# Gathering the first tokens of the last stage by a count of their own, and weighing them on GpSimd

## What was changed

The first four token tiles are gathered once a count `nfirst_i` of y tiles is stored, worked out from the routing for these tokens alone. Their gathers also wait for the low part of the last x tile. GpSimd then weighs and adds them, after all eight gathers, and VectorE no longer does so for these four. The missing tiles wait for nothing on TensorE and add nothing to the count of stored tiles. During the last expert two pieces of weights a tile are due instead of one. The small tables of weights and counts are made later on VectorE, two transposed tiles go to two PSUM buffers, and 28 warming transposes stand behind the first two tiles in place of 34 and twice 14.

```diff
gb_first = [gb[0][:], gb[1][:], g_more[2][:], g_more[3][:]]
+
+        def x2_psum(second):
+            return C_ps[:].rearrange("p (k c) -> p k c", k=DK) if second else X2_ps[:]
...
                 pool.wait_ge(xT_landed[j], 16 * ((T + 1 - j) // 2))
+            pool.wait_ge(xTL_ready, T)
             pool.wait_ge(y_filled, 16)
-            pool.wait_ge(r_stores, 2)
-            for j in range(2):
-
-                n_stored = pool.value_load(nstored_i[0:1, j:j + 1], min_val=16 * (NE // 2), max_val=16 * (T // 2 + 1))
-                pool.wait_ge(y_stored[j], n_stored)
-                apart()
+            pool.wait_ge(r_stores, 4)
+            pool.wait_ge(wt_ready, 1)
+
+            def stored(counts, lowest):
+                for j in range(2):
+                    n = pool.value_load(counts[0:1, j:j + 1], min_val=lowest, max_val=16 * (T // 2 + 1))
+                    pool.wait_ge(y_stored[j], n)
+                    apart()
+
+            stored(nfirst_i, 16 * (NE // 2 - 1))
             for u in range(GT):
                                             ).then_inc((g_landed + g_first)[u], 16)
+            for u in range(GT):
+                a, b = ga_first[u], gb_first[u]
+                pool.wait_ge((g_landed + g_first)[u], 32)
+                pool.tensor_scalar(b, b, wt[:, 1, u:u + 1], None, ALU.mult).then_inc(ab_weighed, 1)
+                pool.tensor_scalar(a, a, wt[:, 0, u:u + 1], None, ALU.mult).then_inc(ab_weighed, 1)
+                pool.wait_ge(ab_weighed, 2 * u + 2)
+                pool.tensor_tensor(a, a, b, ALU.add).then_inc(x2_ready, 1)
+            stored(nstored_i, 16 * (NE // 2))
...
                 with act.Else():
-                    act.wait_ge(y_stored[j], 16 * r)
-                    act.sem_inc(y_stored[j], 16)
                     act.sem_inc(y_ready, 1)
...
                     act.wait_ge(a_done, F2K * (g - 1))
-                act.copy(x2TH[j][:, :, n * P:(n + 1) * P], X2_ps[:]).then_inc(x2TH_ready, 1)
+                act.copy(x2TH[j][:, :, n * P:(n + 1) * P], x2_psum(first and g == 0 and n % 2)).then_inc(x2TH_ready, 1)
...
             step(dve.tensor_reduce(et[:, 0:T], cmpT[0][:, 0:T], axis=AX.X, op=ALU.add))
+            step(ts(first_i[:, 0], inc[:, :, GT - 1], float(P - 1), None, ALU.add))
+            step(ts(first_i[:, 1], first_i[:, 0], 7, None, ALU.arith_shift_right))
+            step(ts(small[:, 3], first_i[:, 1], 0.0, None, ALU.max))
+            step(tt(small[:, 4], small[:, 3], tstart, ALU.add))
+            step(dve.tensor_reduce(small[:, 5, 0:1], small[:, 4], axis=AX.X, op=ALU.max))
             dve.wait_ge(r_table, 1)
...
             step(ts(cmpT[1][:], cmpT[0][:], -1.0, 0.0, ALU.add, ALU.max))
+            last_expert = cmpT[1][:, :, NE - 1:NE]
+            step(ts(last_expert, last_expert, 2.0, None, ALU.mult))
             step(ts(cmpT[2][:], cmpT[1][:], float(EP), None, ALU.min))
...
             x_join(2, 1, 0)
-            for j in range(2):
-                step(ts(pairs_i[:, j, 0:1], ntiles_i[:], float(1 - j), None, ALU.add))
-                step(ts(pairs_i[:, j, 1:2], pairs_i[:, j, 0:1], 1, None, ALU.arith_shift_right))
-                ts(nstored_i[:, j:j + 1], pairs_i[:, j, 1:2], 4, None, ALU.logical_shift_left).then_inc(r_stores, 1)
-            dve.wait_ge(r_a2, 1)
-            step(ts(m_s[:, 6], m_s[:, 5], 1.0, 1e-9, ALU.add, ALU.add))
-            step(dve.reciprocal(wt[:, 0], m_s[:, 6]))
-            step(tt(wt[:, 1], wt[:, 0], m_s[:, 5], ALU.mult))
             second_planes(0, True)
...
             h_join(1)
+            for r, (count, to) in enumerate(((small[:, 5, 0:1], nfirst_i), (ntiles_i[:], nstored_i))):
+                for j in range(2):
+                    pair = pairs_i[:, 2 * r + j]
+                    step(ts(pair[:, 0:1], count, float(1 - j), None, ALU.add))
+                    step(ts(pair[:, 1:2], pair[:, 0:1], 1, None, ALU.arith_shift_right))
+                    ts(to[:, j:j + 1], pair[:, 1:2], 4, None, ALU.logical_shift_left).then_inc(r_stores, 1)
+            dve.wait_ge(r_a2, 1)
+            step(ts(m_s[:, 6], m_s[:, 5], 1.0, 1e-9, ALU.add, ALU.add))
+            step(dve.reciprocal(wt[:, 0], m_s[:, 6]))
+            tt(wt[:, 1], wt[:, 0], m_s[:, 5], ALU.mult).then_inc(wt_ready, 1)
             with dve.Fori(0, (T - 5) // 2) as i:
...
                 dve.tensor_scalar(b, b, wt[:, 1, bass.ds(u, 1)], None, ALU.mult).then_inc(gb_scaled, 1)
-                dve.wait_ge(gb_scaled, u + 1)
+                dve.wait_ge(gb_scaled, u + 1 - GT)
                 dve.scalar_tensor_tensor(out=a, in0=a, scalar=wt[:, 0, bass.ds(u, 1)], in1=b,
-            def x2T_low(g, n, j):
+            def x2T_low(g, n, j, first=False):
                 dve.wait_ge(x2TH_ready, GT * g + n + 1)
                 at = slice(n * P, (n + 1) * P)
-                dve.tensor_tensor(x2TL[j][:, :, at], X2_ps[:], x2TH[j][:, :, at].bitcast(F32),
+                dve.tensor_tensor(x2TL[j][:, :, at], x2_psum(first and n % 2), x2TH[j][:, :, at].bitcast(F32),
                                   ALU.subtract).then_inc(x2TL_ready, 1)
...
-            dve.wait_ge(tiles_done, T + 1)
-            for u in range(GT):
-                combine(u, (g_landed + g_first)[u], 32, ga_first[u], gb_first[u])
-                if u == 1:
-                    x2T_low(0, 0, 0)
-                    x2T_low(0, 1, 0)
-                    split_rest(POOL_CH, POOL_CH + 1)
-            x2T_low(0, 2, 0)
-            x2T_low(0, 3, 0)
+            dve.wait_ge(hTL_ready, T)
+            x2T_low(0, 0, 0, True)
+            x2T_low(0, 1, 0, True)
+            dve.wait_ge(l1_done, T)
+            split_rest(POOL_CH, POOL_CH + 1)
+            x2T_low(0, 2, 0, True)
+            x2T_low(0, 3, 0, True)
             group(0, 0)
...
                 with pe.Else():
-                    pe.wait_ge(h_first, t)
-                    pe.wait_ge(h_second, t)
-                    tr(H_ps[:, 0:P], ident[:], ident[:]).then_inc(l1_half, 1)
-                    tr(H_ps[:, F // 2:F // 2 + P], ident[:], ident[:]).then_inc(l1_done, 1)
+                    tr(W_ps[:, 0, 0:P], ident[:], ident[:]).then_inc(l1_half, 1)
+                    tr(W_ps[:, 0, 0:P], ident[:], ident[:]).then_inc(l1_done, 1)
                 with pe.Else():
-                    pe.wait_ge(y_ready, t - 1)
-                    tr(Y_ps[j][:, 0:P], ident[:], ident[:]).then_inc(tiles_done, 1)
+                    tr(W_ps[:, 0, 0:P], ident[:], ident[:]).then_inc(tiles_done, 1)
...
                 pe.wait_ge(x2_ready, u + 1)
-                if not (first and n == 0):
+                if not first:
                     pe.wait_ge(x2TL_ready, u)
+                elif n >= 2:
+                    pe.wait_ge(x2TL_ready, n - 1)
                 if after_out:
                 for k in range(DK):
-                    last = tr(X2_ps[:, k, :], rows[:, k * P:(k + 1) * P], ident[:])
+                    last = tr(x2_psum(first and n % 2)[:, k, :], rows[:, k * P:(k + 1) * P], ident[:])
                 last.then_inc(x2_T, 1)
...
                 half = GT // 2
-                keep_warm(C_ps[:, 0:P], 34)
                 for n in range(half):
                     x2_t(0, n, first=True)
-                    keep_warm(C_ps[:, 0:P], 14)
+                keep_warm(W_ps[:, 0, 0:P], 28)
                 pe.wait_ge(w_split, POOL_CH)
```

More of the change, by code:

```diff
@@ L114, in build @@
         nstored_i = sb("nstored_i", [P, 2], I32)
+        nfirst_i = sb("nfirst_i", [P, 2], I32)
         wready_i = sb("wready_i", [P, T], I32)
@@ L120, in build @@
         small_i = hm[1][:, 256:272].bitcast(I32).rearrange("p (r e) -> p r e", e=NE)
-        pairs_i = hm[1][:, 272:276].bitcast(I32).rearrange("p (r e) -> p r e", e=2)
+        pairs_i = hm[1][:, 272:280].bitcast(I32).rearrange("p (r e) -> p r e", e=2)
+        first_i = hm[1][:, 280:296].bitcast(I32).rearrange("p (r e) -> p r e", e=NE)
         ix = [sb(f"ix{i}", [P, 1], I32) for i in range(2)]
         iy = [sb(f"iy{i}", [P, TOPK], I32) for i in range(2)]
-        sb("to_row_80", [P, 8])
         sc = ExitStack()
@@ L163, in build @@
         xTL = [sb(f"xTL{i}", [P, DK, P], F32R, sc) for i in range(2)]
-        hp = sb("hp", [P, 2 * F], U16, sc)
+        ys = [sb(f"ys{i}", [P, D], F32, sc) for i in range(2)]
         hTp = sb("hTp", [P, 2 * FK, P], U16, sc)
         hc = sb("hc", [P, FK, P], F32, sc)
-        ys = [sb(f"ys{i}", [P, D], F32, sc) for i in range(2)]
+        hp = sb("hp", [P, 2 * F], U16, sc)
         g_more = [sb(f"g_more{i}", [P, D], F32, sc) for i in range(4)]
@@ L269, in build @@
         r_stores = sem("r_stores")
+        wt_ready = sem("wt_ready")
+        ab_weighed = sem("ab_weighed")
         w_landed = [sem(f"w_landed{i}") for i in range(2)]
@@ L418, in _ @@
                 sp.wait_ge(x_stored[j], 16 * (U // 2))
-                sp.wait_ge(y_stored[j], 16 * ((T + 1 - j) // 2))
         @block.gpsimd
```

## The computation

```python
top2 = np.argpartition(-noisy_logits, 2, axis=1)[:, :2]   # noisy_logits = x @ w_gate + noise
top2_w = softmax over the two
for e in range(8):
    for k in range(2):
        mask = top2[:, k] == e
        h = np.maximum(x[mask] @ w1[e], 0.0)              # 512 -> 1024
        out[mask] += top2_w[mask, k, None] * (h @ w2[e])  # 1024 -> 512
# the last layer, on out
h = np.maximum(np.maximum(out @ u1, out @ u2), out @ u3)  # 512 -> 768, three times
return h @ w_out                                          # 768 -> 512
```

## The kernel as it stood

| | |
|---|---|
| time, median of 3 runs | 1179.12 us (1178.63 to 1180.84) |
| time of the profiled execution | 1181.95 us |
| its span | 1180.4 us |
| TensorE busy | 1133.9 us (96%) |
| VectorE, ScalarE, GpSimd busy | 585.2, 378.8, 410.4 us |
| granted TensorE clock, mean | 0.981 |
| TensorE busy, 755 to 760 us and 760 to 765 us | 4.43 and 0.11 us |
| TensorE busy, 740 to 745 us and 745 to 750 us | 2.73 and 3.07 us |
| granted clock, 745 to 750 us and 765 to 770 us | 0.57 and 0.54 |

### Its profile

How to read it: one execution, slowest core, us unless ns; L and a number is a source line. 1 busy time by engine, 2 the same in 40 slices (tenths; PEclk the granted TensorE clock), 3 DMA queues, 4 the chain that set the end, 5 groups by cost and what they waited for, 6 DMA issues and landing times.

```text
span 1180.4 us, 22142 instructions
## 1 busy us (share of the span) xinstructions
PE 1133.9 (96%) x6683; PEld 956.3 (81%) x6684; DVE 585.2 (50%) x685; ACT 378.8 (32%) x511; POOL 410.4 (35%) x397
## 2 busy tenths in 40 slices
PE   7998879999999999999999999699999999999998
PEld 7987858888888888888888888598888888888887
DVE  5777846557574665745647455443631323132120
ACT  3666124334353343443434334211111111111111
POOL 4442055526455363462745526422110202010000
PEclk9999799999999999999999999899999999999999
DMA  9886266957768586675786758632111201110001
GB/s 355 306 315 209 71 155 188 217 144 205 195 166 190 141 204 171 168 190 144 196 198 169 195 126 190 163 95 62 45 54 36 63 36 54 54 36 18 18 9 63
DMA packets 215956, 165.71 MB, mean 140 GB/s; under 512 B 178048, under 2 KB 179712, under 8 KB 215872
## 3 DMA queue, kind: packets, MB, share of 16 engines
q1 hardware_dynamic: 190192, 86.56, 27.8%
q0 software_dynamic: 18032, 62.66, 19.5%
q10 hardware_dynamic: 7680, 15.73, 3.5%
HBM read 95.19 MB, written 28.31 MB: 105 GB/s over the span
## 4 chain that ended last, share of the span: by engine, by line
PE 82%; DMA 2%; issue 1%; DVE 1%; POOL 1%; ACT 0%; ACTq 0%; POOLq 0%; SPq 0%; DVEq 0%
PE A_ps L1206 8%; PE A_ps L1208 8%; PE A_ps L1207 8%; PE H_ps L1206 8%; PE Y_ps L1206 8%; PE Y_ps L1208 8%; PE Y_ps L1207 8%; PE H_ps L1207 8%; PE H_ps L1208 8%; DMA hTp<-hp 2%; PE C_ps L1206 1%; PE X_ps L1206 1%; PE C_ps L1207 1%; PE X_ps L1207 1%; PE X_ps L1208 1%; PE C_ps L1208 1%
## 5 line engine op out<-in xcount | busy, mean ns | idle before, releaser
L473 POOL TENSOR_TENSOR wL<-raw,wH 128x1024 f32 (+1 forms) x68 | 175.0, 2574 | 132.4 <-ACT wH L676 122.2
L1206 PE MATMUL H_ps<-wH,xTH 128*128 (+1 forms) x424 | 168.3, 397 | 8.9 <-DVE xTL L966 5.3
L1206 PE MATMUL A_ps<-x2TH,wH 128*128 128x512 f32 (+1 forms) x456 | 174.8, 383 | 1.4 <-DVE x2TL L1037 1.4
L978 DVE COPY hc<-hTp 128x2048 uint16<-128x2048 uint16 x55 | 109.6, 1994 | 129.1 <-DMA hTp<-hp 129.1
L1208 PE MATMUL A_ps<-x2TH,wL 128*128 128x512 f32 (+1 forms) x456 | 172.6, 379 | 0.0
L1207 PE MATMUL A_ps<-x2TL,wH 128*128 128x512 f32 (+1 forms) x456 | 172.6, 378 | 0.0
L1206 PE MATMUL Y_ps<-wH,hTH 128*128 x424 | 166.2, 392 | 1.9 <-DVE hTL L983 1.9
L1208 PE MATMUL H_ps<-wH,xTL 128*128 (+1 forms) x424 | 166.7, 393 | 0.0
L1207 PE MATMUL H_ps<-wL,xTH 128*128 (+1 forms) x424 | 166.7, 393 | 0.0
L1207 PE MATMUL Y_ps<-wL,hTH 128*128 x424 | 166.0, 391 | 0.0
L1208 PE MATMUL Y_ps<-wH,hTL 128*128 x424 | 166.0, 391 | 0.0
(11 more groups left out here) (189 smaller groups left out, 1628.9 us busy)
## 6 DMA issues: line engine op xcount, KB each, us to landing
raw<-weights POOLq DMA_DIRECT2D x68, 512.0 KB, 4.6
y_rows<-ys ACTq DMA_DIRECT2D x53, 256.0 KB, 2.3
vS<-vW SPq DMA_DIRECT2D x24, 520.0 KB, 5.8
qs<-qT SPq DMA_DIRECT2D x24, 256.0 KB, 4.7
x_rows<-xp SPq DMA_DIRECT2D x24, 256.0 KB, 3.6
out<-raw SPq DMA_DIRECT2D x24, 256.0 KB, 2.0
kB<-kW SPq DMA_DIRECT2D x6, 892.0 KB, 8.9
raw<-weights SPq DMA_DIRECT2D x8, 512.0 KB, 3.7
```

Of the source, the lines that this page charges most:

```text
L473: pool.tensor_tensor(wL[:, bass.ds(at, CH)], raw[j][:], wH[:, bass.ds(at, CH)].bitcast(F32), ALU.subtract).then_inc(w_split, 1)
L978: dve.tensor_copy(hc[:].bitcast(U16).rearrange("p k (c two) -> p two k c", two=2), hTp[:].rearrange("p (two k) c -> p two k c", two=2)).th ...
L1206: mm(out_, xH, wH_, start=first, stop=False)
```

## On the chip

Run time went up by 1.6%.

The changed kernel took 1198.72 us (median of 4 runs, 1194.19 to 1202.73) against 1179.54 us (4 runs, 1178.63 to 1180.84): a ratio of 1.0161, with a 95% interval of 1.0122 to 1.0200. It is slower by about 19 us.

What follows compares the result with a forecast made beforehand. It took TensorE, busy for 96% of the span, as the bound. Its sum of -3 (passage), +10 (held tiles) and -3 (given back) made about 4 us slower: 1183 us, range 1169 to 1191 us.

Steps and rivals of the forecast that it cites:

- the held ScalarE: Last expert tiles: ScalarE takes the weights of two pairs of chunks in one tile and is held until 715.6 us.
- the passage: From the expert tiles to the last stage: earlier gathers let its products start at 768 to 771 us, gaining 1 to 4.
- two held tiles: Last expert: two tiles start late, 5.5 us and 3 to 6 us, so the low part of x comes 9 to 12 later.
- given back by the last tiles: End of the last expert: the last tiles have no more loads to wait for, which returns 3 us.
- the first stop: Last expert, tile of 714.92 us: it can start only at about 720.5 us, 5.5 us late.
- the last low part of x: End of the expert tiles: ready at 747.6 us at the pace of before, the gathers may then start; delayed 9 to 12.
- the weighing of two tiles: Passage, on GpSimd after all eight gathers (10 us): three operations, estimated at 3 us per token tile.
- The way to the other side: Last tiles: doubled loads land without holding ScalarE, gathers start near 743 us, time 1170 us; chance of faster 0.36.

## Afterwards

### Why the prediction had the direction right and the size wrong

**The main cause is the doubled loads.** With two pieces of weights a tile ScalarE holds four chunks in a row, and there are two raw buffers. It waits for loads (10.41 us for one of them) in front of the copy of the next x, and TensorE stands twice, 6.0 and 7.1 us, for the low part of that x. Put alone into the kernel before, this one doubling cost 8.8 us by the medians (1190.0 against 1181.23 us), 0.9% by the ratio of the runs (0.6 to 1.2%). Taken alone out of the changed kernel, it gave back 12 of the 19 us (1186.79 us left).

**The second cause is the weighing on GpSimd.** With one piece a tile, moving the weighing back to VectorE took the changed kernel from 1186.79 to 1180.26 us, 6.5 us less, and the ratios to the kernel before do not overlap (1.0032 to 1.0084, then 0.9982 to 1.0028). With the doubled loads left in, the same move took it from 1198.72 to 1194.28 us, 4.4 us less, which their intervals do not separate. The move undoes two things at once, the slower engine and the place behind all eight gathers; how much each of them costs was not measured. With both the doubled loads and the weighing undone it ran at 1.0005 of the kernel before (0.9982 to 1.0028). So the two account for the loss as far as it can be measured.

**Right: that the held ScalarE would stop two tiles.** The prediction's sum had three terms: 3 us gained in the passage, 10 us for two held tiles, and 3 us given back by the last tiles, 4 us slower in all. It read from the trace of before that ScalarE would be held until the second pair of chunks has landed, and that everything behind it in its order moves with it. It gave 5.5 us for the first stop and 3 to 6 us for the second; they were 6.0 and 7.1 us. Put alone into the kernel before, the doubling cost 8.8 us, near the 10 less 3 of this sum.

**Wrong in size: what the held tiles cost.** The prediction left out that the clock falls in a stop: the two held up products ran 1.6 and 1.9 us longer. It also put what the last tiles give back at 3 us. By the end of the last tile they gave back about 7: two waits of 2.3 and 1.9 us were gone, and the last down product ran at full clock, 5.6 instead of 8.1 us. The errors cancel in part, but not by the last low part of x. It was done at 755.9 us, 8.4 us later than before; that this looks like the predicted 9 to 12 us less 3 is luck, since the tiles had come to this place 3.2 us earlier in this trace. Counted from the tiles it is 11.6 us later, where the sum has 7: 4.6 us short.

**Wrong: the passage.** This is the step that failed by most. From that low part to the first product of the last stage the prediction counted 20 to 23 us and called the passage a gain of 1 to 4 us, 3 in its sum. It took 28.0 us (755.9 to 783.96), where it had taken 24.1 before: a loss of 3.9 us, and 6.9 us short of the sum. The changed kernel with one piece a tile, in which nothing holds ScalarE longer than before, bears it out: it was no faster than the kernel before but slower, 1186.79 us, by 0.3 to 0.8%. Three terms were short. The gathers began 2.2 us after the low part, and not at once. From the first gather to the first weighing went 11.2 us, not 10. And the weighing of two tiles took 9.0 us, not 6. The estimate for it was taken from a GpSimd tensor_scalar of 64 partitions by 512 with constants as operands, 0.615 us. The same operation with a column of weights as its operand took 1.56 to 1.64 us for 128 by 512, and the sum of two tiles 1.26 us. The held tiles and the passage together account for the trace: the 4 us of the prediction's sum with 4.6 and 6.9 us added are the 15.5 us that the changed kernel lost from these tiles on, and the early start takes 3.2 of them off again.

The Trainium skill, in "GPSIMD Engine Reference", section 4.1 (Engine selection), says that elementwise work belongs on VectorE, that GpSimd is about 2x slower with two inputs, and that one input runs at roughly line rate. By that rule the weighing should not have moved. The trace agrees for the sum, 1.26 us against 0.68 us for VectorE's subtraction of two tiles of this size; for the one-input multiplication it does not, with 1.56 us against 0.48 us on VectorE.

**Wrong: the range.** The sum of the prediction was 4 us slower, 1183 us, with 1191 us as its upper bound. With the held tiles and the passage both short, the traced run, the fastest of four, was already at 1194.19 us. The other three of the changed kernel took up to 8.5 us more, and there is no trace of them, so what spreads them, and with it the last 7 of the 19 us, stays open.

**The way to the other side fell.** It supposed that the loads would land without holding ScalarE and that early gathers would give some 9 us. With the doubled loads and the weighing both undone, so that nothing holds ScalarE longer than before, the gathers did start 8.7 us earlier in the trace (750.88 instead of 759.54; 5.7 us counted from the tiles) and the time was the same. They did not start near the predicted 743, as GpSimd stood for 7.5 us behind the last low part of x. And they meet two things that hardly moved: VectorE's last step for a missing tile, which ended at 759.1 us (760.8 before), and the 28 warming transposes, which took 5.17 us at the low clock and ran 3.4 us past the operands they waited beside. That is read from the trace; neither was taken out in a run.

### What to carry to other kernels

An engine that copies from a pair of buffers and also feeds the main engine should not be given more pieces in a row than there are buffers, unless the main engine can spare the wait: here everything behind them in its program order waited for the loads. Read the slack from the trace: the doubled piece moved ScalarE's copy of x by 10 us against the tiles, and only some 4 of them were to spare, so TensorE stood for 6. And price an operation by a row with the same shape and the same kind of operands on the same engine; a row of 64 partitions with constants said 0.6 us where 128 partitions with a column of weights took 1.6.

### What the runs showed of the hardware

A GpSimd multiplication of 128 by 512 by a column of weights took 1.56 us and more (the third tile's second took 2.06), which is longer than the addition of two whole tiles, 1.26 us. The 0.615 us of the multiplication with constants was for 64 partitions. A GpSimd copy of 128 partitions by 576, of 16-bit values, took 0.667 us, so the number of partitions alone is unlikely to make the difference; whether the column does was not tried.

In the changed kernel with one piece a tile GpSimd was idle for 8.48 us before its first gather, and 7.6 us of that lay behind the last low part of x; with both parts undone the idle time was 8.26 us. The profile gives no releaser for it. A transfer of 0.02 MB on the instruction queue fell at 745.0 to 745.5 us in the first and at 747.0 to 747.5 us in the second, 3 to 3.9 us ahead of the gather. Whether GpSimd waited for it was not tried.

In the kernel before with the loads doubled, the tiles reached the last expert 4.75 us earlier than in the kernel before (699.17 instead of 703.92 us), and in the changed kernel 3.2 us earlier. In the changed kernel with the weighing on VectorE they reached it 2.6 us later (706.53 us). Of these three only the last two make the tables later. So an early start of the tiles is no mark of this: it varies from trace to trace by as much.
